# Reversed-head value rows: turned in device memory by a DMA instead of by products with an exchange matrix

**Profiler page.** One profiled execution on the slowest core, in us unless ns is written; L12 is line 12 of the kernel. 1 busy time (PEld: TensorE's weight loads), 2 busy tenths in 40 slices (PEclk: granted clock), 3 DMA queues, 4 the chain that ended last, 5 costly groups with the idle time before them and its releaser, 6 DMA issues.

```text
span 1404.2 us, 31127 instructions
## 1 busy us (share of the span) xinstructions
PE 1284.9 (92%) x12416; PEld 824.3 (59%) x12416; DVE 782.6 (56%) x1189; ACT 497.0 (35%) x1088; POOL 529.7 (38%) x722
## 2 busy tenths in 40 slices
PE   0477689999999999999999999999999999999998
PEld 0376546656565656666565656666565666665555
DVE  7877666564757546564757546564757555341101
ACT  2433434334343434334343344334343342321100
POOL 4505082633545453633555452633544452000000
PEclk9996789999999999999999999999999999999999
DMA  9600101010010101010010101010010100000000
GB/s 197 233 15 14 44 2 35 11 35 27 2 43 2 49 14 35 11 35 27 2 43 2 50 14 35 11 35 27 2 43 2 48 13 2 10 1 17 1 0 17
DMA packets 43248, 42.27 MB, mean 30 GB/s; under 512 B 27600, under 2 KB 32976, under 8 KB 43088
## 3 DMA queue, kind: packets, MB, share of 16 engines
q1 hardware_dynamic: 39632, 35.40, 9.2%
q10 hardware_dynamic: 3456, 4.72, 0.9%
HBM read 35.39 MB, written 4.72 MB: 29 GB/s over the span
## 4 chain that ended last, share of the span: by engine, by line
PE 79%; DVE 8%; POOL 5%; issue 4%; ACT 2%; DMA 1%; SPq 0%; DVEq 0%; ACTq 0%; POOLq 0%
PE mo L450 27%; PE mo L464 16%; PE mo L457 14%; PE mo L471 7%; PE tr L512 3%; PE sc L545 3%; POOL chain_tmp L331 2%; PE sc L576 2%; PE mo L479 2%; PE sc L551 1%; DMA un<-in_a_im_dram 1%; PE tr L596 1%; POOL un L332 1%; PE sc L538 1%; PE tr L605 1%
## 5 line engine op out<-in xcount | busy, mean ns | idle before, releaser
L464 PE MATMUL mo<-x2T,w_sb 128*128 128x384 f32 x864 | 298.4, 494 | 4.7 <-ACT x2T L651 4.7
L464 PEld LDWEIGHTS mo<-x2T,w_sb 128*128 128x128 f32 x864 | 157.9, 190 | 107.3 <-ACT x2T L651 7.1
L450 PE MATMUL mo<-xT,wg_sb 128*128 128x384 f32 x576 | 207.9, 498 | 0.0
L450 PE MATMUL mo<-xT,wv_sb 128*128 128x384 f32 x576 | 205.8, 494 | 0.0
L457 PE MATMUL mo<-h,wo_sb 128*128 128x384 f32 x576 | 198.5, 490 | 0.0
L886 DVE TENSOR_TENSOR QT<-QT,MB 96x768 f32<-96x768 f32 x96 | 100.2, 1044 | 86.1 <-PE sc L545 52.8
L450 PEld LDWEIGHTS mo<-xT,wg_sb 128*128 128x128 f32 x576 | 107.2, 193 | 66.1 <-issue 2.4
L457 PEld LDWEIGHTS mo<-h,wo_sb 128*128 128x128 f32 x576 | 105.0, 190 | 63.5 <-issue 1.4
L450 PEld LDWEIGHTS mo<-xT,wv_sb 128*128 128x128 f32 x576 | 104.4, 190 | 61.2
L755 ACT COPY MK<-KT 96x768 f32<-96x768 f32 x80 | 74.0, 926 | 180.9 <-DVE KT L876 180.7
L876 DVE TENSOR_TENSOR KT<-KT,MB 96x768 f32<-96x768 f32 x96 | 118.2, 1231 | 1.6 <-DVE h L857 1.5
(11 more groups left out here) (138 smaller groups left out, 1805.8 us busy)
## 6 DMA issues: line engine op xcount, KB each, us to landing
kn<-in_k_dram SPq DMA_DIRECT2D x16, 288.0 KB, 4.4
qn<-in_q_dram SPq DMA_DIRECT2D x16, 288.0 KB, 4.4
out_dram<-x2T ACTq DMA_DIRECT2D x24, 192.0 KB, 1.9
un<-in_a_re_dram SPq DMA_DIRECT2D x15, 288.0 KB, 3.1
un<-in_a_im_dram SPq DMA_DIRECT2D x15, 288.0 KB, 3.3
w_sb<-in_moe_w_dram SPq DMA_DIRECT2D x3, 1152.0 KB, 15.1
vc<-in_v_dram SPq DMA_DIRECT2D x32, 72.0 KB, 2.3
vraw<-in_v_dram SPq DMA_DIRECT2D x32, 72.0 KB, 2.3
```

The lines of the kernel that those rows point to most:

```text
L450: last = nc.tensor.matmul(mo[bank][:, 0:TOK], w[:, c, g * P:(g + 1) * P], xT[:, c, :], start=c == 0, stop=c == KM - 1)
L464: last = nc.tensor.matmul(mo[bank][:, 0:TOK], w3_sb[i][:, c, g * P:(g + 1) * P], x2T[:, c, :], start=c == 0, stop=c == KM - 1)
```

**Timings so far.**

| | before |
|---|---|
| median of 3 runs | 1407.9 us (1406.4 to 1408.64) |
| the profiled execution | 1405.97 us, span 1404.2 us |
| PE, PEld busy | 1284.9 us (92%), 824.3 us (59%) |
| DVE, ACT, POOL busy | 782.6, 497.0, 529.7 us |
| HBM read, written | 35.39 MB, 4.72 MB |

**Reference program.**

```python
B, H, S, D = 4, 8, 768, 48
for t in range(S):
    ar, ai = (a_re_n[:, :, t, :, None], a_im_n[:, :, t, :, None])
    new_re = ar * S_re - ai * S_im
    new_im = ar * S_im + ai * S_re
    kv = np.einsum('bhd,bhe->bhde', k[:, :, t], v[:, :, t])
    S_re, S_im = (new_re + kv, new_im)
    y[:, :, t] = np.einsum('bhd,bhde->bhe', q[:, :, t], S_re)
x = y.transpose(0, 2, 1, 3).reshape(B * S, H * D)
g = x @ w_gate                                   # 384 -> 1536
x = (g * sigmoid(g)) * (x @ w_val) @ w_out       # -> 384
out = np.maximum(np.maximum(x @ w1, x @ w2), x @ w3) @ w2_out   # 384 -> 768 -> 384
```

**Change tried.** The value rows of the two reversed heads of a quad are first copied by a DMA from the input to a scratch tensor in device memory, in falling token order: one copy of 288 KB (1,536 rows of 192 bytes) for each batch and quad. The first two are issued before the weight loads, those of batch b + 1 in the slots of the second unit of batch b. `load_v` waits for the copy and then loads the rows of these heads from the scratch straight into `vr`. The first `load_v` moves from ahead of the weight loads to behind them. The products with `flip`, ScalarE's copies out of the bank into `vr`, the buffer `vraw` and the making of `flip` are gone.

```diff
-        vraw, vr = sb("vraw", [P, NC, D]), sb("vr", [P, NC, VW])
+        vr = sb("vr", [P, NC, VW])
+        v_turned = nc.dram_tensor("v_turned", (B, QUADS, HG, S, D), FP32, kind="Internal").ap()
-        flip = sb("flip", [P, P])
+        v_copied = [sem(f"v_copied{i}") for i in range(QUADS)]
+            def turn_v(b, q):
+
+                sp.dma_start(v_turned[b, q], v[b, q * HQ + HG:(q + 1) * HQ, ::-1, :]).then_inc(v_copied[q], 16)
+
             def load_v(b, p):
-                src = v.rearrange("b h (u n s) d -> u s (b h) n d", u=UNITS, s=CH)[unit_of(p)]
-                faces = (src, src[:, :, ::-1, :])
-                rows = [faces[h // HG][:, bass.ds(b * H + (p // SLOTS * H + quad_of(p) * HQ + h), 1)].rearrange(
-                    "s o n d -> s (o n) d") for h in range(HQ)]
+                bq, q = p // SLOTS, quad_of(p)
+                src = v.rearrange("b h (u n s) d -> b u h s n d", u=UNITS, s=CH)[bq, unit_of(p)]
+                back = v_turned.rearrange("b q i (u n s) d -> b q u i s n d", u=UNITS, s=CH)[bq, q, UNITS - 1 - unit_of(p)]
+                rows = [src[q * HQ + h] if h < HG else back[h - HG] for h in range(HQ)]
+                sp.wait_ge(v_copied[q], 16 * (bq + 1))
+                sp.sem_inc(sp_gate, 1)
...
-                    dst = vraw[:, n:n + NU, :] if h // HG else vc[:, n:n + NU, VPAD:VPAD + D]
+                    dst = (vr if h // HG else vc)[:, n:n + NU, VPAD:VPAD + D]
...
             load_a(0, 1)
-            load_v(0, 0)
+            for i in range(QUADS):
+                turn_v(0, i)
...
             for p in range(EARLY):
+                load_v(0, p)
                 load_kq(0, p + 1)
                 if p + 2 <= EARLY:
                     load_a(0, p + 2)
-                if p > 0:
-                    load_v(0, p)
             for p in range(EARLY, B * SLOTS):
                 if p + 1 < B * SLOTS:
                     load_a(0, p + 1)
                     load_kq(0, p + 1)
+                if unit_of(p) and p // SLOTS + 1 < B:
+                    turn_v(p // SLOTS + 1, quad_of(p))
                 load_v(0, p)
...
-                        nc.tensor.transpose(tr[f % 2][:, i * E2:(i + 1) * E2], KT[:, lo:lo + CH], ident[0:E2, 0:E2])
-                    last = nc.tensor.matmul(tr[f % 2][:, 4 * E2:4 * E2 + 2 * D], flip[:],
-                                            vraw[:, a[1] * 2:a[1] * 2 + 2, :].rearrange("s n d -> s (n d)"),
-                                            start=True, stop=True)
+                        last = nc.tensor.transpose(tr[f % 2][:, i * E2:(i + 1) * E2], KT[:, lo:lo + CH],
+                                                   ident[0:E2, 0:E2])
                     last.then_inc(tr_filled[f % 2], 1)
...
-                    nc.scalar.copy(KN[:, a[1]], tr[f % 2][:, 0:4 * E2])
-                    nc.scalar.copy(vr[:, a[1] * 2:a[1] * 2 + 2, VPAD:VPAD + D],
-                                   tr[f % 2][:, 4 * E2:4 * E2 + 2 * D].rearrange("s (n d) -> s n d", d=D)).then_inc(
-                        tr_drained[f % 2], 1)
+                    nc.scalar.copy(KN[:, a[1]], tr[f % 2][:, 0:4 * E2]).then_inc(tr_drained[f % 2], 1)
...
-            seq(nc.gpsimd.memset(flip[:], 0.0))
-            seq(nc.gpsimd.affine_select(out=flip[:], in_=flip[:], compare_op=ALU.not_equal, fill=1.0, base=1 - P,
-                                        pattern=[[1, P]], channel_multiplier=1))
```

**Forecast.** TensorE was taken to set the pace of fourteen woven slots, a latency chain that of the first two: 1407.9 - 6.6 - 1.8 = 1399.5 us, plus half a microsecond for savings turned into waits: 1400.0, range 1396.8 to 1403.6.

**After the run.** Run time stayed within half a per cent, down by 0.37%.

| | before | after |
|---|---|---|
| median of 11 runs | 1408.64 us (1405.23 to 1411.56) | 1403.13 us (1400.93 to 1404.89) |
| ratio | | 0.9963, 95% interval 0.9951 to 0.9974 |
| span of the profiled execution | 1404.2 us | 1401.3 us |
| PE, PEld, ACT busy | 1284.9, 824.3, 497.0 us | 1272.9, 812.2, 490.1 us |
| HBM read, written | 35.39, 4.72 MB | 37.75, 7.08 MB |

The change makes the kernel 0.37% faster, 5.2 us by the ratio. 96 flip instructions are gone from TensorE and 48 copies from ScalarE.

What follows compares the result with a forecast made beforehand.

Steps and rivals of the forecast that it cites:

- Main cause: Fourteen woven slots: TensorE sets the pace, so dropping three pairs of flip instructions, 0.66 us in step K, shortens each.
- The saving per slot: Step K of each woven slot: 0.4 to 0.55 us less, 5.6 to 7.7 us over fourteen slots.
- the third group of transposes: Step K, released by ScalarE's copy into vr: claimed to start 0.2 to 0.35 us earlier without flips.
- The 0.22 us off its tail: End of step K, behind the third group of transposes: one pair of flip instructions gone, 0.22 us less.
- ScalarE's other copy holds the drain back: Step K's bank: filled about 0.2 us earlier, drained after one copy, but ScalarE's other copies hold part back.
- The gain of the first two slots: Latency chain through step U to the key turn, K directly ahead: about 0.9 us a slot, 1.8 in all.
- the cost of nothing: Scratch copies: claimed to cost TensorE nothing.
- 35 us in hand: Weight stream pushed back by two copies ends near 60 us; second slot's keys, queued behind, are wanted at 100.13.
- all value loads have some 60 us in hand: Value loads: issued near a slot's start and wanted some 60 us later.

Runs made afterwards that it cites:

- another variant of the old version: Kernel before with only the third group of step K's transposes placed one feed-forward unit later; 1407.01 us, ratio 0.9986.
- the first experiments: Follow-ups listed first: kernel after without scratch copies, 1401.98 us; kernel after with one product per four transposes put back, 1406.63 us. Which ones are meant is not stated.

**Why the prediction was right, and where its sum was off.**

The forecast was 1400.0 us (1396.8 to 1403.6), a gain of 7.9 us; measured were 1403.13 us and 5.2 us by the ratio. Direction and range held, and the likeliest value was too low by three.

- **Main cause: right.** The kernel is faster because TensorE, which sets the pace of the fourteen woven slots, no longer runs three pairs of exchange products in each, and the bank they share with the key transposes is drained by one ScalarE copy instead of two. Step K of a steady slot fell from 2.07 to 1.71 us. With products of the same size put back alone, the kernel took 1406.63 us, 3.5 more, and the step 1.94: 3.5 of the 5.2 us gained are TensorE's products.
- **The saving per slot was mis-sized.** The forecast was 0.4 to 0.55 us a slot, 5.6 to 7.7 in all. The step measured 0.36 and the slots 0.28 on average: 3.9 us in the profiled pair. The term that was too large is the estimate that the third group of transposes would start 0.2 to 0.35 us earlier. It started 1.32 us after the first, where it had started 1.46 after: 0.14 earlier. (The 0.22 us off its tail came as forecast, 0.61 to 0.39.) The forecast's own argument, that ScalarE's other copy holds the drain back, was right and taken too lightly: the removed products had covered part of the wait for the bank, which rose from 2.7 to 7.3 us in the steady part, 0.19 to 0.50 in the slot looked at.
- **Part of the rest is given back behind the step.** In the slots with the last feed-forward layer, TensorE comes earlier to a wait for VectorE. In the profiled pair this wait grew by 0.8 us, and where it is longest a slot became only 0.15 us shorter (85.04 to 84.89) and not 0.36. With the third group of transposes moved out of the bank wait, in the old and in the new version, this wait grew by 3.3 and 3.7 us, the two versions differed by 0.67 us in slots without it and 0.33 in slots with it, and the new version gained nothing that its runs show (1402.77 us against 1403.13).
- **The gain of the first two slots was lost behind them.** The forecast took 1.8 us off these slots and put the scratch copies' cost to TensorE at nothing. The way from the start of step K (the key transposes) to the start of step U (keys times values) did fall by 0.73 and 0.74 us in the two slots, 1.5 in all. Of this 0.7 us was left where VectorE has multiplied the keys and queries at the end of the second slot (162.57 us for 163.23): these stretches run at a clock that changes (0.77 on average from 94 to 154 us before), and in the first slot step U began 0.5 us earlier and ended at the same time, since about the last microsecond of it ran at the low clock. This part of the loss is not shown to be the change's: the same first two slots, in another variant of the old version, ended 1.0 us later than in the profiled old one. The step that failed is the cost of nothing. The third slot's preparation, from that VectorE step to the next transposes, became 1.7 us longer (30.33 to 32.03), and with the copies to the scratch taken out it was 30.34 again. The load of decay factors that it waits for was issued 0.4 us later and took 4.38 us instead of 3.29. With the copy issued behind the value loads it still took 4.05 and the preparation 31.57, so most of this comes with the changed issue stream; why the load takes longer there stays open.
- **The copies cost little, by luck of the margin.** The forecast put them at a few microseconds ahead of the weights and called 35 us in hand. They took some 25 us, at 23 GB/s. The second slot's keys were still issued 22.8 us ahead of their use. The sentence that all value loads have some 60 us in hand was wrong for the first slot, where they are issued up to 77 us and needed at 92. Taking all copies out gave 1401.98 us, which the intervals do not tell from 1403.13.

The profiled pair differs by 2.9 us in its spans (3.9 gained in the steady part, 1.0 lost ahead of it) and the medians by 5.5. The profiled execution of before took 1405.97 us, 2.7 under its median, and the one of after 1403.09, at its median. Each of the two has one fall of the clock in its steady part, so falls do not part these two executions, but they are a likely part of how executions of one kernel differ: over the 23 runs of before beside the first experiments, the time rises as the mean granted clock falls (0.977 at 1405.89 us, 0.970 at 1413.13; correlation -0.85). Only one execution of each kernel was profiled, so how the 5.5 us split over the stages is known for this pair alone.

**What to carry to other kernels.**

Before pricing a removed instruction by its duration, look at what its engine waits for next: an instruction ahead of a wait is partly free, and the wait grows by what is removed. Where two engines hand a bank back and forth, count the round trip through the bank (fill, copy, copy) and not the instructions. These copies in short rows within device memory cost little only because what they delayed had tens of microseconds in hand: they held back all that was issued behind them, 25 us here. And a load that the critical chain waits for can take longer when the instructions issued around it change, so read its landing time again after such a change.

**What the runs showed of the hardware.**

- A 288 KB copy from device memory to device memory in rows of 192 bytes ran at 23 GB/s, by which it takes some 12.8 us; loads of 288 KB of keys, queries or decay factors landed in 3 to 5 us. Short rows alone are not the reason: the value loads, 72 KB each in the same rows of 192 bytes, landed in 1.9 to 2.3 us in the second slot. Two copies issued together (12 to 28 us) and one alone (170 to 178 us) moved the same 23 GB/s. In the windows view of after both kept a DMA share of 0.19, so most of the 16 DMA engines stood idle:

```profile
12.00:28.00 16.00, 0.59 (x2) 0.16 (x2) 14.62 (x36) 1.73 (x3) 3.96 (x9) 1.00 0.19 23
170.00:178.00 8.00, 4.46 (x10) 2.73 (x11) 6.75 (x11) 7.11 (x11) 0.00 (x0) 0.52 0.19 23
```

  The Trainium skill, DMA: Bandwidth & Descriptors, section "Why a DMA increments its semaphore by 16 and not by 1", says that a DMA uses the largest number of engines up to 16 that divides the outermost dimensions of both sides. By that rule this copy, whose outermost dimension is the two heads, would run on an estimated two. The low share agrees in kind and not in size: 0.19 of 16 engines is three engines' worth. A copy with another outermost dimension wasn't run.
- The issuing engine is held up too: SyncE's issue of the first two copies took 14.1 us, of the next 16 weight loads 19.5 us where it had been 7.4, and in the third slot two value loads behind a copy took 13.0 us to issue where they had taken 1.0.
- TensorE's granted clock fell from the 2.4 to the 1.2 GHz level behind a wait of 2.10 us in one slot of after and not behind one of 2.23 us in a like slot of the same execution; in before it fell behind one of 1.90 us and not behind two of 1.97 and 1.96.
